# The seam between attention and a feed-forward: one block of instructions in place of two, with the first feed-forward chunks among the last pair's transposes

## The edit

Attention's five functions are no longer a block of their own: each engine's list of attention is called at the head of its list in the one remaining block. The last full step (pair 15) also splits x of the first feed-forward block into its high and low part. The two steps behind it are taken apart and mixed with the feed-forward's first three chunks. The six (twelve recorded) warm-up matmuls ahead of the feed-forward are gone. So that the feed-forward's buffers don't lie on tiles that attention still uses, tiles are placed in another order, block 0 uses the other half of `x_parts`, and GpSimd's constants and VectorE's `quarters` are filled later. New waits guard what is still shared.

```diff
@@ attention, tensor: PAIRS steps in the loop, the other two as two functions
-            for p in range(PAIRS + 2):
-                now, turn, load = p < PAIRS, 0 < p <= PAIRS, p < PAIRS - 1
+            for p in range(PAIRS):
+                turn, load = p > 0, p < PAIRS - 1
...
+            def last_turns_early():
+                p = PAIRS
+                turn_probs(p - 1, "p0", 2, [(0, 0, 0), (1, 0, 0)])
+                turn_probs(p - 1, "p1", 4, [(0, 1, 0), (0, 1, 1), (1, 1, 0), (1, 1, 1)])
+                mix_right(p - 2)
+                turn_probs(p - 1, "p2a", 5, [(0, 2, c) for c in range(3)])
+                turn_probs(p - 1, "p2b", 6, [(1, 2, c) for c in range(3)])
+                turn_probs(p - 1, "p3a", 7, [(0, 3, c) for c in range(4)])
+
+            def last_turns_late():
+                p = PAIRS
+                turn_probs(p - 1, "p3b", 8, [(1, 3, c) for c in range(4)])
+                mix_left(p - 1)
+                turn_probs(p - 1, "p4", 9, [(0, 4, c) for c in range(4)])
+                turn_probs(p - 1, "p4end", 9, [(0, 4, 4)])
@@ attention, scalar
+            for p in range(PAIRS):
+                turn, last = p > 0, p == PAIRS - 1
                 if p > 1:
                     copy_left(p - 2)
+                if last:
+
+                    act.wait_ge(s["turned_ready"], turned_count(p - 1, "ends"))
+                    act.wait_ge(s["first_loaded"], 48)
+                    split_x(0)
+                exponent(p, 0, 0)
+                exponent(p, 0, 1)
+                exponent(p, 1, 0)
                 if turn:
                     copy_probs(p - 1, "p0", 0, (0, 1))
+                exponent(p, 1, 1)
+                if last:
+                    split_x(1)
+                    split_x(2)
...
+                exponent(p, 3, 0)
+                exponent(p, 3, 1)
+                if last:
+                    split_x(3)
                 if turn:
                     copy_end(p - 1)
+                exponent(p, 4, 0)
+            copy_left(PAIRS - 2)
+
+            def copies_early():
+                p = PAIRS
+                copy_probs(p - 1, "p0", 0, (0, 1))
+                copy_probs(p - 1, "p2a", 2, (0,))
+                copy_probs(p - 1, "p2b", 2, (1,))
+                copy_probs(p - 1, "p3a", 3, (0,))
+                copy_right(p - 2)
+
+            def copies_late():
+                copy_end(PAIRS - 1)
+                copy_left(PAIRS - 1)
@@ attention, vector
                 if turn:
                     invert(p - 1, True)
                     copy_probs(p - 1, "p1")
+                if last:
+                    split_x(0)
+                maximum(p, 2)
...
+                if last:
+                    split_x(1)
+                maximum(p, 3)
...
+            dve.wait_ge(s["weights_split"], PAIRS - 1)
+            split_x(2)
+            split_x(3)
+            invert(PAIRS - 1, True)
+            copy_probs(PAIRS - 1, "p1")
+
+            def copies_late():
+                copy_probs(PAIRS - 1, "p3b")
+                copy_probs(PAIRS - 1, "p4end")
@@ rest, gpsimd
+            attend_gpsimd(pool)
+
+            pool.wait_ge(att["mixed_right_ready"], PAIRS)
             step = Chain(pool, s["constant_steps"])
@@ rest, hidden_chunk (and alike in split_x)
-                    high, low = (x_parts[:, bass.ds(n % 2 * (2 * K) + at + k, 1), :] for at in (0, K))
+                    high, low = (x_parts[:, bass.ds((n + 1) % 2 * (2 * K) + at + k, 1), :] for at in (0, K))
@@ rest, tensor
-            for _ in range(WARM_FEED):
-                nc.tensor.matmul(hidden[:, 0, 0:P], ident[:], ident[:], start=True, stop=True)
+            last_turns_early, last_turns_late, mix_right = attend_tensor(pe)
+
+
+            pe.wait_ge(att["probs_ready"], 5 * PAIRS - 1)
+            hidden_chunk(0, 0)
+            last_turns_early()
+            hidden_chunk(0, 1)
+            last_turns_late()
+            hidden_chunk(0, 2)
+            mix_right(PAIRS - 1)
             for f in range(F):
-                hidden_chunk(0, f)
+                if f >= LAG:
+                    hidden_chunk(0, f)
                 if f >= LAG:
                     rows_chunk(0, f - LAG)
@@ rest, scalar
-            for k in range(K):
-                split_x(0, k)
-            for f in range(F):
+            copies_early, copies_late, copy_right = attend_scalar(act, functools.partial(split_x, 0))
+
+            act.wait_ge(att["weights_split"], PAIRS)
+            chunk(0, 0)
+            copies_early()
+
+            round_g(0, 0)
+            chunk(0, 1)
+            copies_late()
+            chunk(0, 2)
+            round_g(1, 1)
+            copy_right(PAIRS - 1)
+
+            act.wait_ge(att["turned_ready"], turned_count(PAIRS, "p4end"))
+            for f in range(LAG, F):
                 chunk(0, f)
-                if f > 0:
-                    round_g(f - 1, f - 1)
+                round_g(f - 1, f - 1)
@@ rest, vector
-            for k in range(K):
-                split_x(0, k)
-            for f in range(F):
-                if f > 0:
-                    softplus(f - 1, f - 1)
-                if f > 1:
-                    remainder(f - 2, f - 2)
+            copies_late = attend_vector(dve, functools.partial(split_x, 0))
+
+            softplus(0, 0)
+            remainder(0, 0)
+            copies_late()
+            softplus(1, 1)
+            for f in range(LAG, F):
+                softplus(f - 1, f - 1)
+                remainder(f - 2, f - 2)
+                if f == SPLIT_AT[0] - 1:
+                    fill_quarters()
```

More of the change, by code:

```diff
@@ L10 @@
+import functools
 import itertools
@@ L31 @@
 NOWHERE = 1 << 20
-WARM_FIRST, WARM_FEED = 9, 6
+WARM_FIRST = 9
 GROUP = 32
@@ L107, in build @@
             x_stored = sem("x_stored")
-            attention(nc, qf, kf, vf, w_in, w_out, w_gate, w_skip, x_heads, ident, win, wout, x_raw, router,
-                      x_stored, sem, sb, ps, (B, H, S, D, PAIRS, JP, CH, FULL, TAIL, SCALE, DM, FF, E))
+            attended = attention(nc, qf, kf, vf, w_in, w_out, w_gate, w_skip, x_heads, ident, win, wout, x_raw, router,
+                                 x_stored, sem, sb, ps, (B, H, S, D, PAIRS, JP, CH, FULL, TAIL, SCALE, DM, FF, E))
             rest(nc, x_heads, x_sorted, out, w1, w2, ident, win, wout, x_raw, router,
-                 x_stored, PAIRS, feed, sem, sb, ps, (N, DM, FF, E, EF))
+                 x_stored, PAIRS, attended, feed, sem, sb, ps, (N, DM, FF, E, EF))
 def attention(nc, qf, kf, vf, w_in, w_out, w_gate, w_skip, x_heads, ident, win, wout, x_raw, router,
@@ L118, in attention @@
     with own:
+        HALF = FF // 2
+        probsT = sb(own, "probsT", [P, 2, CH, S])
         x_pair = sb(own, "x_pair", [P, S])
[L120 to L124, removed]
-        ROW = [P * i * (i + 1) // 2 for i in range(FULL + 1)]
-        probs = sb(own, "probs", [P, 2, ROW[FULL]])
-        probs_end = sb(own, "probs_end", [P, S])
-        probsT = sb(own, "probsT", [P, 2, CH, S])
         neg_max = sb(own, "neg_max", [P, CH, 2])
@@ L133, in attention @@
         inverse = sb(own, "inverse", [P, CH, 2])
-        HALF = FF // 2
+        sb(own, "gap", [P, TILES * (DM + 2) + DM // P * TILES * P + TILES * P + 2 * DM // P * TILES * P
+                        - (2 * CH * S + S + 8 * CH)])
+        k_nat = sb(own, "k_nat", [P, 2, CH, 2, D])
+        q_nat = sb(own, "q_nat", [P, 2, CH, 2, D])
         stage = sb(own, "stage", [P, 2, HALF])
+        qT = sb(own, "qT", [P, 2, S])
+        kT = sb(own, "kT", [P, 2, S])
+        assert 2 * (2 * CH * 2 * D) + 2 * HALF + 2 * (2 * S) == 2 * DM // P * TILES * P + 10 * TILES * P
+        ROW = [P * i * (i + 1) // 2 for i in range(FULL + 1)]
+        probs = sb(own, "probs", [P, 2, ROW[FULL]])
+        probs_end = sb(own, "probs_end", [P, S])
+        v_nat = sb(own, "v_nat", [P, 2, 2, CH, D])
         scores = ps(own, "scores", [P, 4, BANK])
@@ L183, in score_tile, with sync @@
             return scores[:, b:b + 2, 0:P * (i + 1)] if i < FULL else scores[:, b:b + 2, 0:S // 2]
-        block = own.enter_context(nc.Block())
-        @block.sync
-        def _(sp):
+        def sync(sp):
             def load_qk(p):
@@ L254, in _, with gpsimd @@
                           .then_inc(s["first_loaded"], 16)
-            sp.wait_ge(s["first_loaded"], 48)
-        @block.gpsimd
-        def _(pool):
+        def gpsimd(pool):
             nc.gpsimd.memset(ident[:], 0.0).then_inc(s["ident_zero"], 1)
@@ L292, in _, with tensor @@
                             scale(i, two)
-            pool.wait_ge(s["weights_split"], PAIRS)
-        @block.tensor
-        def _(pe):
+        def tensor(pe):
             def bank_free(step, name):
@@ L385, in _ @@
                 turn_qk(0, name)
-            for p in range(PAIRS + 2):
-                now, turn, load = p < PAIRS, 0 < p <= PAIRS, p < PAIRS - 1
-                if now:
-                    score(p, 0)
-                    score(p, 1)
+            for p in range(PAIRS):
```

(85 more changed lines are left out.)

8 lines of the change are left out of this document (2 added, 6 removed).

## The program it belongs to

```python
def _attn_ref(q, k, v):                       # q, k, v: (4, 8, 576, 64)
    scores = 1.0 / np.sqrt(D) * np.matmul(q, k.transpose(0, 1, 3, 2))
    mask = (pos[:, None] // 64) >= (pos[None, :] // 64)
    scores = np.where(mask, scores, -1000000000.0)
    attn = np.exp(scores - np.max(scores, axis=-1, keepdims=True))
    attn = attn / (np.sum(attn, axis=-1, keepdims=True) + 1e-09)
    return np.matmul(attn, v)

def _moe_ref(x, w_in, w_out):                 # x: (2304, 512), w_in: (512, 2048), w_out: (2048, 512)
    h = x @ w_in
    g = np.maximum(h, 0.0) + np.log1p(np.exp(-np.abs(h)))
    return g @ w_out

def reference(...):
    x = attention(q, k, v).transpose(0, 2, 1, 3).reshape(2304, 512)
    x = _moe_ref(x, w_in, w_out)
    return _moe2_ref(x, ...)                  # skip gate, 8 experts, one per token
```

## Where the time went without the edit

| what | value |
|---|---|
| median time | 705.7 us |
| time of the profiled execution | 705.3 us |
| its span in the profile | 703.7 us |
| TensorE busy (PE) | 678.7 us, 96% |
| VectorE busy (DVE) | 434.2 us, 62% |
| ScalarE busy (ACT) | 404.9 us, 58% |
| GpSimd busy (POOL) | 163.3 us, 23% |
| share of the chain of work that ended last, by engine | PE 61%, DVE 4%, DMA 2%, issue 2% |
| last matmul of attention begins (merged with 19 others) | 202.27 us |
| first matmul of the feed-forward, after 12 warm-up records | 207.31 us |

### One profiled run, no edit

The page is one execution under the profiler, slowest core; times in us unless marked ns, Lnnn a source line. Parts: engine busy times, 40 slices in busy tenths (PEclk is TensorE's granted clock), DMA queues, the critical chain, the costliest instruction groups (busy, mean ns, idle before and its releaser), DMA issues.

```text
span 703.7 us, 12962 instructions
## 1 busy us (share of the span) xinstructions
PE 678.7 (96%) x4002; PEld 522.7 (74%) x4002; DVE 434.2 (62%) x1049; ACT 404.9 (58%) x990; POOL 163.3 (23%) x227
## 2 busy tenths in 40 slices
PE   7999999999988999999999999999999999999895
PEld 5555565655567999989998989898989898874442
DVE  5766666666637667567766766676667656845222
ACT  3676666676746565756565656565656565542221
POOL 2867676767640000001000200020002000103111
PEclk9999999999999999999999999999999999999998
DMA  9455755553311000200020002000200010069271
GB/s 203 108 158 132 187 147 153 132 160 99 98 46 42 1 1 1 91 0 12 0 89 0 9 0 89 0 0 0 89 0 12 0 45 0 3 245 361 54 259 25
DMA packets 79439, 53.73 MB, mean 76 GB/s; under 512 B 61192, under 2 KB 64264, under 8 KB 79392
## 3 DMA queue, kind: packets, MB, share of 16 engines
q1 hardware_dynamic: 75952, 50.60, 24.3%
q0 software_dynamic: 1920, 1.73, 0.9%
q10 hardware_dynamic: 1520, 0.82, 0.5%
HBM read 41.18 MB, written 16.28 MB: 82 GB/s over the span
## 4 chain that ended last, share of the span: by engine, by line
PE 61%; DVE 4%; DMA 2%; issue 2%; SPq 1%; ACT 0%; DVEq 0%; POOL 0%; ACTq 0%; POOLq 0%
PE hidden L944 9%; PE rows_out L957 9%; PE rows_out L955 9%; PE hidden L945 9%; PE hidden L946 9%; PE rows_out L956 9%; PE hidden L1050 2%; PE rows_out L1065 2%; DMA softplus_done<-x_sorted 1%; PE turned_y L982 1%; DVE log L1330 1%; DVE g L1331 1%; PE misc L991 1%; DVE series L1327 1%; PE misc L1000 1%
## 5 line engine op out<-in xcount | busy, mean ns | idle before, releaser
L944 PE MATMUL hidden<-x_parts,w_in_high 128*128 (+1 forms) x384 | 132.6, 345 | 2.2 <-DVEq L1333 2.2
L1158 ACT ACTIVATE mag<-hidden 128x384 f32<-128x384 f32 x96 | 47.3, 492 | 150.7 <-PE hidden L946 150.5
L945 PE MATMUL hidden<-x_parts,w_in_high 128*128 (+1 forms) x384 | 129.3, 337 | 0.0
L946 PE MATMUL hidden<-x_parts,w_in_low 128*128 (+1 forms) x384 | 129.3, 337 | 0.0
L893 POOL DMA_INDIRECT x_sorted<-y,slot x18 | 20.5, 1138 | 416.3 <-DVE slot L1382 412.6
L957 PE MATMUL rows_out<-w_out_high,g_low 128*128 128x512 f32 x288 | 114.1, 396 | 0.0
L955 PE MATMUL rows_out<-w_out_high,g_high 128*128 128x512 f32 x288 | 113.7, 395 | 0.4 <-DVE g_low L1340 0.4
L956 PE MATMUL rows_out<-w_out_low,g_high 128*128 128x512 f32 x288 | 113.5, 394 | 0.0
L944 PEld LDWEIGHTS hidden<-x_parts,w_in_high 128*128 128x128 f32 x384 | 72.1, 188 | 10.4 <-DVEq L1333 3.7
L444 ACT ACTIVATE probs<-scores,neg_max 128x128 f32<-128x128 f32 (+3 forms) x128 | 67.1, 530 | 20.7 <-DVE neg_max L520 16.8
L266 POOL TENSOR_SCALAR probs<-probs,inverse 128x128 f32<-128x128 f32 (+3 forms) x128 | 65.8, 535 | 51.8 <-DVE inverse L541 51.8
(11 more groups left out here) (181 smaller groups left out, 1063.4 us busy)
## 6 DMA issues: line engine op xcount, KB each, us to landing
whole_w<-in_moe_w_dram SPq DMA_DIRECT2D x12, 1024.0 KB, 11.2
x_heads<-x_pair SPq DMA_DIRECT2D x16, 288.0 KB, 2.1
x_raw<-x_heads SPq DMA_DIRECT2D x6, 768.0 KB, 5.7
out_dram<-y SPq DMA_DIRECT2D x6, 768.0 KB, 4.1
q_nat<-in_q_dram SPq DMA_DIRECT2D x32, 128.0 KB, 2.7
v_nat<-in_v_dram SPq DMA_DIRECT2D x32, 128.0 KB, 2.4
stage<-in_moe_w_in_dram SPq DMA_DIRECT2D x8, 512.0 KB, 4.1
stage<-in_moe_w_out_dram SPq DMA_DIRECT2D x8, 512.0 KB, 3.8
```

The costliest lines, as they stand in the source:

```text
L944: nc.tensor.matmul(o, win["high"][:, k, cols], high, start=(k == 0), stop=False)
L945: nc.tensor.matmul(o, win["high"][:, k, cols], low, start=False, stop=False)
L946: last = nc.tensor.matmul(o, win["low"][:, k, cols], high, start=False, stop=(k == K - 1))
```

## On the chip

New time over old: 0.9914, so faster.

| | before | changed |
|---|---|---|
| median time, first measurement | 705.68 us (705.54 to 706.03, 4 runs) | 700.13 us (698.52 to 700.94, 4 runs) |
| ratio | | 0.9914, 95% interval 0.9899 to 0.9930 |
| span of the profiled execution | 703.7 us | 699.3 us |
| TensorE busy | 678.7 us, 96% | 676.8 us, 97% |

Two later measurements of the same kernel, told with the experiments, gave 0.9911 (0.9895 to 0.9927) and 0.9892 (0.9876 to 0.9908).

A forecast was written before the change was run, and what follows sets the result against it. TensorE was taken to set the pace without being kept full at the seam; 6.2 us of idle time and warm-up less 0.3 us of new waits gives 5.9 us, so 699.8 us from 705.7, range 698.2 to 702.6.

The forecast's parts named there:

- the sum: Seam of attention and feed-forward on TensorE: 6.2 us to be had less 0.3 us of waits gives 5.9 us.
- What could be had: TensorE at the seam: idle 0.99, 1.31, 0.88 and 1.62 us plus 1.43 us of warm-up, 6.2 us in all.
- The warm-up, counted as a cost of 1.43 us: TensorE ahead of the feed-forward's first real matmul: 1.43 us of warm-up matmuls no longer needed, counted as gain.
- x's split hidden in the last full step: ScalarE's four copies, VectorE's four subtractions go into idle 1.02 and 1.77 us; the step should hardly grow.
- 0.3 us of new waits: Chunk 0 waits for VectorE's last two subtractions; softplus stands ahead of copies freeing the transposes' banks: 0.3 us lost.
- The other side: Softplus delays transposes in three places (about 2.2 us each), last step grows 1.75 + 2.06 us: about 710 us; slower 0.03.
- All of it reaches the end: Feed-forward is a dense chain on TensorE, so each microsecond gained ahead of it should reach the end.

## Review

### Why the prediction was right

Forecast were 699.8 us (698.2 to 702.6) from 705.7 us and a clear gain; measured were 700.13 us, and 700.27 and 699.15 us when the changed kernel ran again. Direction, size and range held. That the number came so near is in part luck: the stretch that the change acts on gained 7.1 us where the sum had 5.9 us net, and in the first measurement what executions lose at the start and at the end of the program took back somewhat more than the sum was short. The main cause of the outcome is that TensorE, which sets the pace, no longer stands still between attention and feed-forward. From pair 15's first scores to the start of the feed-forward's fourth chunk it takes 25.59 us in place of 32.69 us, in both further traces of the changed kernel too (25.59 and 25.60 us), and what follows is a dense chain on the same engine that starts that much earlier.

- **What could be had, put at 6.2 us from the idle entries and the warm-up.** Too small: the stretch gained 7.1 us, with the new waits already taken off and with one wait of the sum, 0.33 us for a copy, still there. The sum left out the 0.17 us ahead of the fourth chunk, and most waits read about 0.2 us too short in the idle entries, because the modelled end of a matmul lies behind the moment when the next could have started: the wait of 0.66 us for the copies was worth 0.90 us from start to start. The net of 5.9 us was undersized by 1.2 us. The Trainium skill, "Perfetto Trace Analysis", section "Identifying the Most-Contended Engine", says that matmul busy time is not a good measure of how close a kernel is to roofline, because pipelined instructions look smaller in the trace. This trace agrees that busy time misleads, but here the matmuls look larger: records of 0.34 us start 0.175 us apart.
- **The warm-up, counted as a cost of 1.43 us.** The sum came out right, the reason was incomplete. Taken out of the kernel before by itself it made that kernel slower, 708.02 for 706.56 us (medians), because x's split still had to be waited for and in the trace the granted clock then read 0.57 over 4 us. It could be removed only because chunk 0 now follows at once behind attention's matmuls; put back there it lengthened the stretch by 1.14 us, at a clock of 1.00.
- **x's split hidden in the last full step.** Right: that step takes 9.67 us in place of 9.68 us. With the split behind the step the kernel took 703.77 us, 3.5 us more than the changed kernel.
- **0.3 us of new waits.** Right in kind, near in size: chunk 0, which waits for VectorE's third subtraction, takes 0.19 us longer than chunk 1 (2.36 for 2.17 us), and one transpose waits 0.33 us for a copy. The second was there before as well.
- **The other side, softplus in the way of the last pair's copies, 10 us given back.** It did not come about. ScalarE's softplus takes about 2 us per chunk, and but for that one wait of 0.33 us its copies were done by the time TensorE had used up its own work.
- **All of it reaches the end.** Nearly. The last block of the feed-forward takes 0.2 us longer in the changed kernel and its variants, and all blocks together 0.3 us, not because block 0 uses the other half of `x_parts` (tried alone in the kernel before: 706.31 for 706.78 us, ratio 0.9995). Around that, single executions vary by 2 to 4 us: by a fall of TensorE's clock in the first 30 us that delays attention when it is long, and by loads of routed rows of 5.9 to 7.5 us at the end. From the last transposes of y to the end, four traces of the kernel before and its variants have 71.3 to 72.5 us and nine of the changed kernel and its variants 71.7 to 73.5 us; these ranges overlap, so whether the end gives a little back stays open. The gains of the three measurements, 5.55, 6.3 and 6.9 us, lie at or below the 6.9 us that the stretch and the last block allow. With TensorE's first pauses filled in both kernels it was 7.4 us.

How the gain divides, by kernels that had a part of the change: one block, without the warm-up and with x split early but without the mixing, takes 703.92 for 706.56 us and shortens the stretch by 2.5 us; chunk 0 ahead of the last transposes adds 2.0 us to that (702.53 us), and chunks 1 and 2 add 2.6 us.

### What to carry to other kernels

Where one phase hands over to the next and both run on the same busy engine, look at every engine's idle entries on both sides of the seam: work of the next phase that needs nothing of the last one's result can fill the last waits of the first, and its slow first operations (a split, a softplus) fit in idle time of the helpers. Price a wait of TensorE from start to start and not by its idle entry. Do not take warm-up matmuls out before the pause that they fill is gone.

### What the runs showed of the hardware

- In the kernel before without its warm-up, a pause of 2.77 us on TensorE, behind the last pair's transposes and their waits, was followed by a granted clock of 0.57 over 4 us. In the changed kernel with x split behind the last full step, a pause of 2.61 us there was not: the clock read 1.00, and chunk 0's matmuls are 0.175 us apart.
- In the first 30 us the granted clock fell to about 0.50 at different moments in nine of ten traces of the same instructions, between 12 and 27 us, though from 8 us on no pause there was longer than 1.91 us. With twelve matmuls that nobody reads put into these pauses, which left none over 1.01 us, it read 1.00 there in all three traces.
- Late in the program, in the experts' matmuls, the clock read 0.50 in 656 to 658 us in two of the thirteen traces; eight matmuls of 512 columns took 2.96 and 3.63 us there, for 1.94 us at 1.00.
- Ending one block and starting another cost TensorE 1.40 us from start to start (3.61 us against 2.21 us in the changed kernel, for the same mix with and without a block's end behind it; 2.20 us in one block without the mixing). In it is the wait until every engine has finished, ScalarE's last copy among them.
